# Attention in a three-part layer: a head's coefficients computed over three steps of VectorE in place of one

### Which function is being tuned?

```python
scores = scale * np.matmul(q, k.transpose(0, 1, 3, 2))
scores = np.where(causal, -1e9, scores)
a = np.exp(scores - scores.max(-1, keepdims=True))
a /= a.sum(-1, keepdims=True) + 1e-09
local = np.matmul(a, v)
phi = lambda x: np.where(x > 0, x, np.exp(x) - 1.0) + 1.0
mem_ret  = np.einsum('bhsd,bhde->bhse', phi(q), M_prev)
mem_norm = np.einsum('bhsd,bhd->bhs', phi(q), z_prev)[..., None] + 1e-06
g = 1.0 / (1.0 + np.exp(-beta))[None, :, None, None]
out = g * mem_ret / mem_norm + (1 - g) * local
```

### Which lines change?

The three operations of `coefficients`, issued together behind step 0 of a head's slot before, become three functions, called behind steps 0, 1 and 2. Their waits go with them. Phi's sum for the next pair is issued behind step 3 of a pair, where it was step 4 before. The loop runs two steps longer, since the last head's product now falls there. Other engines' programs are the same.

```diff
-            def coefficients(h):
-                a = h % 2
+            def denominators(h):
                 dve.wait_ge(o_ready, NT * (h + 1))
-                dve.tensor_tensor(den[:, :, :], o_sb[a][:, :, D::DV],
+                dve.tensor_tensor(den[:, :, :], o_sb[h % 2][:, :, D::DV],
                                   bass.AP(eps, 0, [[2, P], [0, NT], [1, 2]]), ALU.add).then_inc(fin_chain, 1)
+
+            def inverses(h):
                 dve.wait_ge(fin_chain, 2 * h + 1)
                 dve.reciprocal(rden[:, :, :], den[:, :, :]).then_inc(fin_chain, 1)
+
+            def coefficients(h):
                 dve.wait_ge(fin_chain, 2 * h + 2)
                 if h >= 2:
                     dve.wait_ge(parts_done, 2 * (h - 1))
-                dve.tensor_tensor(coef[a][:, :, :], rden[:, :, :], gates[:, h:h + 1, :].to_broadcast([P, NT, 2]),
-                                  ALU.mult).then_inc(coef_ready, 1)
+                dve.tensor_tensor(coef[h % 2][:, :, :], rden[:, :, :],
+                                  gates[:, h:h + 1, :].to_broadcast([P, NT, 2]), ALU.mult).then_inc(coef_ready, 1)
 
             phi_sum(0)
-            for g in range(STEPS + 6):
+            for g in range(STEPS + 8):
...
-                if g >= 10 and g % NT == 0:
-                    coefficients(g // NT - 2)
-                if g % (2 * NT) == 4 and g // (2 * NT) + 1 < PAIRS:
+                if g >= 10 and g % NT < 3:
+                    (denominators, inverses, coefficients)[g % NT](g // NT - 2)
+                if g % (2 * NT) == 3 and g // (2 * NT) + 1 < PAIRS:
                     phi_sum(g // (2 * NT) + 1)
```

### What did one profiled run look like?

How to read it: one execution, slowest core, us unless ns; L and a number is a source line. 1 busy time by engine, 2 the same in 40 slices (tenths; PEclk the granted TensorE clock), 3 DMA queues, 4 the chain that set the end, 5 groups by cost and what they waited for, 6 DMA issues and landing times. The chain is left out here.

```text
span 1229.3 us, 19114 instructions
## 1 busy us (share of the span) xinstructions
PE 1106.5 (90%) x6132; PEld 924.4 (75%) x6132; DVE 570.4 (46%) x1233; ACT 425.7 (35%) x878; POOL 520.9 (42%) x571
## 2 busy tenths in 40 slices
PE   1888888989869999999999999999159999999996
PEld 1777777878758888888888888887148888888885
DVE  2687878777743333333333333333350426681410
ACT  2565666656432111111112112111133434343432
POOL 4688889887410000000100000000165768986752
PEclk9899999998989999999999999999569999999998
DMA  6778899886430010000000000003271335662100
GB/s 141 184 205 224 203 230 235 220 216 177 96 125 9 19 34 18 17 17 17 17 17 17 17 17 17 26 9 112 85 253 36 129 104 184 216 198 93 62 25 0
DMA packets 66956, 123.68 MB, mean 101 GB/s; under 512 B 9946, under 2 KB 21506, under 8 KB 66886
## 3 DMA queue, kind: packets, MB, share of 16 engines
q1 hardware_dynamic: 62278, 111.27, 32.1%
q0 software_dynamic: 4608, 11.51, 3.1%
HBM read 70.60 MB, written 16.23 MB: 71 GB/s over the span
## 5 line engine op out<-in xcount | busy, mean ns | idle before, releaser
L740 POOL DMA_INDIRECT idlist<-ids,pos x18 | 18.9, 1050 | 449.0 <-DVE pos L980 449.0
L925 DVE TENSOR_TENSOR gs<-pg,sig 128x512 f32<-128x512 f32 x54 | 37.3, 691 | 243.1 <-ACT sig L863 243.1
L367 PE MATMUL heads_out<-v_hl,pTH 128*128 128x208 f32 x480 | 125.8, 294 | 0.0
L369 PE MATMUL heads_out<-v_hl,pTL 128*128 128x208 f32 x480 | 119.8, 282 | 0.0
L1397 DVE CAST wH<-w_raw 128x1024 fp32r<-128x1024 f32 x56 | 49.0, 877 | 148.7 <-PE ph L1247 104.9
L863 ACT ACTIVATE sig<-pg 128x512 f32<-128x512 f32 x54 | 32.3, 598 | 247.1 <-PE pv L777 247.1
L346 PE MATMUL turned<-ident,probs 128*128 128x128 f32 (+1 forms) x480 | 76.6, 269 | 27.7 <-DVE pTL L492 26.5
L369 PEld LDWEIGHTS heads_out<-v_hl,pTL 128*128 128x128 f32 x480 | 95.7, 199 | 0.0
L1404 DVE TENSOR_TENSOR wL<-w_raw,wH 128x1024 fp32r<-128x1024 f32 x64 | 92.8, 1459 | 6.2 <-ACT wH L1325 6.2
L367 PEld LDWEIGHTS heads_out<-v_hl,pTH 128*128 128x128 f32 x480 | 95.6, 199 | 0.0
L1245 PE MATMUL ph<-wH,cxH 128*128 x200 | 82.4, 412 | 12.6 <-POOL cxL L1170 12.6
(11 more groups left out here) (187 smaller groups left out, 2878.5 us busy)
## 6 DMA issues: line engine op xcount, KB each, us to landing
w_raw<-w SPq DMA_DIRECT2D x64, 512.0 KB, 4.3
kH_st<-kH SPq DMA_DIRECT2D x64, 144.0 KB, 2.8
kL_st<-kL SPq DMA_DIRECT2D x64, 144.0 KB, 3.0
gv_raw<-gv_chunks SPq DMA_DIRECT2D x12, 512.0 KB, 5.6
v_raw<-v_pairs SPq DMA_DIRECT2D x16, 320.0 KB, 4.0
y_mid<-yr SPq DMA_DIRECT2D x18, 264.0 KB, 2.1
q_raw<-q_pairs SPq DMA_DIRECT2D x16, 288.0 KB, 3.7
k_raw<-k_pairs SPq DMA_DIRECT2D x16, 288.0 KB, 5.0
```

The lines of the kernel that those rows point to most:

```text
L367: pe.matmul(out[:, 0:WIDE], pTH[g % 2][:, part], values, start=False, stop=False, skip_group_check=True)
L369: last = pe.matmul(out[:, 0:WIDE], pTL[g % 2][:, part], values, start=False, stop=(j == i), skip_group_check=True)
```

### What were the times without the change?

| what | before |
|---|---|
| time, median of 3 runs | 1230.4 us (1229.49 to 1233.67) |
| the profiled execution: its time, its span | 1231.23 us, 1229.3 us |
| granted TensorE clock, mean (share of full speed) | 0.965 |
| busy over the span: TensorE, VectorE, GpSimd, ScalarE | 90%, 46%, 42%, 35% |
| busy from 180 to 240 us (60 us of attention): TensorE | 53.32 us |
| the same: VectorE, GpSimd, ScalarE | 47.85, 50.31, 36.81 us |
| the same: mean share of the 16 DMA engines | 0.91 |
| VectorE, 32 of each: sum, reciprocal, product (mean) | 332, 217, 537 ns |
| VectorE, phi's sum (mean) | 764 ns |

### What was predicted before the run?

The prediction took a four-engine loop per pair of heads in attention as the bound: 14 x 3.2 = 45 us, less 3 us for slack, is 42 us more, giving 1272 us, range 1256 to 1283.

### Faster or slower?

Change in run time: +6.0%.

| | before | after |
|---|---|---|
| time, median | 1231.38 us (4 runs, 1229.49 to 1233.67) | 1306.01 us (4 runs, 1303.95 to 1306.89) |
| ratio, with its 95% interval | 1 | 1.0602 [1.0581, 1.0623] |
| profiled execution: time, span | 1231.23, 1229.3 us | 1306.89, 1304.9 us |
| granted TensorE clock, mean | 0.965 | 0.923 |

The kernel became 6% slower, about 75 us, where 42 us were forecast; the measured time lies above the range.

A forecast was written before the change was run, and what follows sets the result against it.

The forecast's parts named there:

- the loop: Attention stage: a loop through four engines, from TensorE's pair start via VectorE's product and GpSimd's split, sets a pair's length.
- GpSimd's fixed order: GpSimd: finishing waits for the product and the split stands behind it, so everything from there moves by 3.2 us.
- next to no slack: TensorE's pair starts: no slack in most pairs, as ten later waits lost about 1 us each.
- the stages behind attention: Stages after attention's first about 325 us: untouched by the change.
- the direction: Whole kernel: slower, chance 0.94, against 0.03 faster and 0.03 within 0.3%.
- The delay by two steps alone: VectorE in attention: an even head's product moves from step 0 to step 2 of its pair, 3.2 us later.
- fourteen loops: Attention, pairs 1 to 14: the loop closes fourteen times, each 3.2 us longer, 45 us in all.
- 3 us for slack: TensorE's pair starts: about five show no wait, so 3 us come off the 45 us.
- Phi's sum was forecast to do nothing: VectorE in attention: phi's sum a step earlier gains nothing, since GpSimd asks for it only after the split.

The follow-up runs named there:

- Half the delay: Against the changed kernel, sum and reciprocal both behind step 0 and the product behind step 1: 1255.50 us, ratio to the kernel before 1.0198.

### Why was the prediction wrong in size, though it had the loop right?

**Main cause.** The change puts the product of a head's coefficients two steps later, and that product lies in the loop that sets the length of a pair: GpSimd waits for it, finishes the head, and only then splits q and k of the next pair, which the stacking transfers and TensorE's next pair wait for. From a pair's start to the product it took 2.28 us on average over 13 pairs and takes 7.56 us; from the product to the next start 17.32 us and 17.43 us. The 5.28 us of difference, 13 times, are 69 us of the 70 us that the starts of pair 2 and pair 15 moved apart. That the loop runs through GpSimd's order is shown by a kernel that keeps VectorE's new order but splits before it finishes: 1215.5 us, below the 1231 us of the kernel before, with the product still in step 2, 5.54 us after the start on average. Of the 69 us, 34 to 40 us are the later place by itself; the rest is TensorE's clock, as worked out below.

**What was right.** That TensorE's next pair hangs on the product, that GpSimd's fixed order passes a delay on in full, that the loop had next to no slack, that the stages behind attention stay as they are, and the direction. The delay by two steps alone was counted as 3.2 us for each pair, and the runs bear that out: with TensorE kept busy by extra matmuls while it waits, ten pairs that ran at the full clock had their product 4.91 to 6.14 us after their start, 5.36 us on average, which is 3.1 us more than the 2.28 us of the kernel before.

**The step that failed** is the sum: fourteen loops, each longer by the 3.2 us of two steps, less 3 us for slack, 42 us in all. It took the length of the steps from the kernel before, where the clock stood at 0.97 in these pairs, and put at nothing what a longer wait does to TensorE's clock. Before, TensorE waited about 1 us for the stacking; now it waits 4.7 us, the granted clock falls to 0.50 (1.2 GHz) during the wait, and the first steps of the next pair, the very ones that lead to the product, run at half the clock: nine of the pairs 2 to 14 took 7.83 us to the product, where the pairs at the full clock just named took 5.36 us on average. A kernel with all three operations together behind step 2, and no extra matmuls, shows the same within itself: 5.4 to 5.6 us after three starts at a clock of 1.00, about 8.3 us where it had fallen. By these rows the 5.28 us of a pair divide into 2.6 to 3.1 us for the place (4.91 or 5.36 less 2.28) and 2.7 to 2.2 us for the clock, over 13 pairs 34 to 40 us and 34 to 29 us. That division is worked out; what a run shows by itself is that 18 extra matmuls in each wait took the changed kernel from 1306 us to 1286 us, although the clock still fell in three pairs. The place alone, fourteen times 2.6 to 3.1 us or 37 to 43 us, gives about 1268 to 1274 us, around the 1272 us of the forecast; the missing term is the clock.

**The clock.** In the changed kernel the clock was at 1.00 when a wait of 5.91 us began and at 0.50 when the pair behind it started. The Trainium skill describes this under TensorE: Matmul & The Clock Gate, in the section HAM oscillation — how this bites in real kernels: waits for transfers between bursts of matmuls send the array back to half its rate, so that each round starts slow. This case's trace agrees, and adds that the slow start can be inside the loop that made the wait.

**Dealing out and phi's sum.** Whether three separate operations gain VectorE anything was not measured by itself; VectorE was busy for 200.6 of 254.8 us in thirteen pairs before, so it had room. The dealing is not what cost: with all three operations together, but as late, and phi's sum back in step 4, the kernel took 1317.9 us. Phi's sum was forecast to do nothing for the time, because GpSimd asks for it only behind the split; it does not shorten the loop, but its place has a price after all. Beside GpSimd's split it lengthens the split: its four instructions take 4.19 us together in the kernel before, 4.60 us in the changed one, and 5.08 us when phi's sum falls in step 4 behind a late product. Most of the first 0.41 us was made up behind the split, since the way from the product to the next start grew by 0.1 us only; where was not looked into.

### What carries over to other kernels?

Before moving a small operation on an engine with time to spare, look for who waits for it, and what stands behind that waiter in its queue: here a product of 0.16 us sat in front of a split, twelve transfers and TensorE's next pair. Where a moved operation lengthens a wait of TensorE, take the next steps at the lower clock as a case of its own: by the division above that was 29 to 34 of 69 us here. And if a waiter has other work that doesn't need the late result, try putting that work ahead: here it gave back more, 1306 to 1215 us with the result still two steps later, than the late place had cost.

### What did the runs show of the hardware that was not expected?

- The changed kernel stayed in the slow steps: every start of pairs 2 to 15 stood behind a wait of 4.15 us or more, the clock fell during the wait or within 1 us behind it, and 11 of these starts took 7.0 us or more to the product, where none of the 13 starts of pairs 2 to 14 before took over 2.7 us. That the slow steps make the next wait is inferred; it isn't always so, since in the kernel with all three operations together two starts in between stood behind waits of 1.5 us, at a clock of 1.00.
- The length of the wait alone didn't tell whether the clock had fallen. With extra matmuls ahead, a wait of 2.38 us left it at 1.00 and one of 2.04 us at 0.50 behind the next start.
- Half the delay made waits take turns, 4.27, 0.61, 3.67, 0.85 and 4.14 us at five starts in a row, though every pair has the same program.
- VectorE's sum of phi (two inputs in SBUF) and GpSimd's instructions slowed each other: 1.93 us in place of 0.74 us for the sum, 1.93 us in place of 1.43 us for a subtraction beside it. The Trainium skill's page SBUF — State Buffer, in its section on who interferes with whom, says that a VectorE instruction with two SBUF inputs contends with a GpSimd instruction that reads SBUF; the trace agrees.
